# Attention, a cosine MLP and a gated MLP on one core: where side work stands within a step of the first stage

**Trace summary.** How to read it: one execution, slowest core, us unless ns; L and a number is a source line. 1 busy time by engine, 2 the same in 40 slices (tenths; PEclk the granted TensorE clock), 3 DMA queues, 4 the chain that set the end, 5 groups by cost and what they waited for, 6 DMA issues and landing times.

```text
span 1508.4 us, 22215 instructions
## 1 busy us (share of the span) xinstructions
PE 1449.0 (96%) x8400; PEld 1170.2 (78%) x8400; DVE 1055.1 (70%) x1712; ACT 676.4 (45%) x1130; POOL 0.7 (0%) x7
## 2 busy tenths in 40 slices
PE   7899999998998999989999989999999999999998
PEld 5778788876776877767777768887888888878887
DVE  6577766767776676766677765537797979757775
ACT  5566655556555555556555543311111111134442
POOL 0000000000000000000000000000000000000000
PEclk9999999999999999999999999999999999999999
DMA  8521111223323214232132235463252525868774
GB/s 300 189 85 56 54 38 56 91 77 114 111 93 107 99 51 166 79 113 92 71 119 103 99 143 195 168 215 120 101 186 99 194 98 195 289 218 276 245 248 140
DMA packets 91238, 207.10 MB, mean 137 GB/s; under 512 B 8944, under 2 KB 10992, under 8 KB 90352
## 3 DMA queue, kind: packets, MB, share of 16 engines
q1 hardware_dynamic: 86640, 195.07, 37.2%
q10 hardware_dynamic: 4480, 10.49, 1.9%
HBM read 121.63 MB, written 83.89 MB: 136 GB/s over the span
## 4 chain that ended last, share of the span: by engine, by line
PE 54%; DVE 23%; ACT 12%; issue 9%; DMA 1%; ACTq 0%; DVEq 0%; SPq 0%
PE banks L662 18%; PE banks L664 18%; PE banks L663 18%; DVE g_buf L1368 5%; DVE r_buf L1353 5%; DVE r_buf L1351 4%; ACT r_buf L1013 3%; ACT hidden_parts L949 3%; ACT x_raw L985 3%; DVE r_buf L1356 3%; DVE x_parts L1268 1%; DVE stats L1293 1%; DVE stats L1304 1%; DVE ready_unit L1268 1%; DVE raw L1378 1%
## 5 line engine op out<-in xcount | busy, mean ns | idle before, releaser
L662 PE MATMUL banks<-x_parts,weights 128*128 128x512 f32 x868 | 350.0, 403 | 18.5 <-DVE x_parts L1268 15.4
L663 PE MATMUL banks<-x_parts,weights 128*128 128x512 f32 x868 | 340.0, 392 | 0.0
L664 PE MATMUL banks<-x_parts,weights 128*128 128x512 f32 x868 | 340.0, 392 | 0.0
L662 PE MATMUL banks<-hidden_parts,weights 128*128 128x512 f32 x692 | 271.3, 392 | 0.2
L663 PE MATMUL banks<-hidden_parts,weights 128*128 128x512 f32 x692 | 270.2, 391 | 0.0
L664 PE MATMUL banks<-hidden_parts,weights 128*128 128x512 f32 x692 | 270.0, 390 | 0.0
L662 PEld LDWEIGHTS banks<-x_parts,weights 128*128 128x128 f32 x868 | 163.6, 188 | 67.1 <-DVE x_parts L1268 20.0
L1013 ACT ACTIVATE r_buf<-r_buf,half_pi 128x512 f32<-128x512 f32 x144 | 104.3, 724 | 231.3 <-DVE r_buf L1356 230.9
L664 PEld LDWEIGHTS banks<-x_parts,weights 128*128 128x128 f32 x868 | 163.7, 189 | 35.3
L663 PEld LDWEIGHTS banks<-x_parts,weights 128*128 128x128 f32 x868 | 164.1, 189 | 31.4
L1268 DVE TENSOR_TENSOR hidden_parts<-g_buf,hidden_parts 128x512 fp32r<-128x512 f32 x144 | 99.7, 692 | 107.5 <-ACT hidden_parts L949 107.5
(11 more groups left out here) (132 smaller groups left out, 1735.3 us busy)
## 6 DMA issues: line engine op xcount, KB each, us to landing
ready_weights<-ready_unit SPq DMA_DIRECT2D x48, 512.0 KB, 2.7
kq_buf<-kq SPq DMA_DIRECT2D x34, 512.0 KB, 4.7
weights<-ready_weights SPq DMA_DIRECT2D x32, 512.0 KB, 3.3
x_raw<-u_ops SPq DMA_DIRECT2D x56, 256.0 KB, 3.6
raw<-u_ops SPq DMA_DIRECT2D x56, 256.0 KB, 3.6
x_raw<-x_ops SPq DMA_DIRECT2D x19, 512.0 KB, 4.0
v_buf<-vT SPq DMA_DIRECT2D x34, 256.0 KB, 3.8
weights<-ready_weights ACTq DMA_DIRECT2D x16, 512.0 KB, 6.0
```

The lines of the kernel that those rows point to most:

```text
L662: nc.tensor.matmul(out, w_h, x_h, start=first, stop=False)
L663: nc.tensor.matmul(out, w_h, x_l, start=False, stop=False)
L664: return nc.tensor.matmul(out, w_l, x_h, start=False, stop=last)
```

**Old kernel.**

| what | us |
|---|---|
| median of 3 runs | 1511.04 (1507.51 to 1511.1) |
| the profiled execution's own time | 1510.23 |
| its span | 1508.4 |
| TensorE busy in the span | 1449.0 (96%) |
| VectorE busy | 1055.1 (70%) |
| ScalarE busy | 676.4 (45%) |
| TensorE busy from 151 to 300 us | 148.69 of 149 |
| TensorE busy from 300 to 500 us | 187.66 of 200 |
| TensorE busy from 500 to 700 us | 187.73 of 200 |
| TensorE busy from 700 to 890 us | 178.79 of 190 |
| TensorE busy from 890 to 1508 us | 610.49 of 618 |

**Reference program.**

```python
scores = scale * np.matmul(q_c, k_c.transpose(0, 1, 2, 4, 3))      # chunks of 64 tokens
scores = scores - np.max(scores, axis=-1, keepdims=True)
attn = np.exp(scores)
attn = attn / (np.sum(attn, axis=-1, keepdims=True) + 1e-09)
x = np.matmul(attn, v_c)                                           # 4608 tokens x 512
...
h = x @ w_in                                                       # 512 -> 2048
x2 = (h * np.cos(h)) @ w_out                                       # 2048 -> 512
a = x2 @ w1                                                        # 512 -> 1024
b = x2 @ w2
out = (a * b @ w3) @ w_out2                                        # 1024 -> 1024 -> 512
```

**Change tried.** In the first stage, a unit's high half goes from the end of a step on ScalarE to the place between counting turns and the sine, and its low half on VectorE from the end of a step to the place between the angle's reduction and the multiplication by the cosine. The weight sums and the sums of x2 go to between that multiplication and the low half of g. Each sum of x2 (128x1024) is cut into two of 128x512, at eight steps in place of four. The steps of the units and sums are changed, and the order of the stores with them. In the last group of the third stage, VectorE makes the low halves of the fourth stage's first four tiles between its additions; before, it made them after all of them.

```diff
--- before.py
+++ after.py
@@ -87,11 +87,12 @@
 GROUPS, UNITS = 6, 8
 UNIT = (A11, A12, A21, A22, S1, S3, S2, S4)
 UNIT_RAW = (0, 1, 2, 3, 3, 2, 0, 1)
-UNIT_AT = {2: 0, 3: 1, 6: 2, 7: 3, 10: 4, 11: 5, 12: 6, 14: 7}
-SUM_AT = {7: 0, 10: 1, 11: 2, 12: 3}
+UNIT_AT = {2: 0, 3: 1, 4: 2, 6: 3, 8: 4, 10: 5, 11: 6, 12: 7}
+SUM_AT = {6: 0, 7: 1, 9: 2, 10: 3}
 
 SUMS = ((3, 2, 3, ALU.add), (2, 0, 2, ALU.subtract), (0, 3, 0, ALU.subtract), (1, 1, 0, ALU.subtract))
-T_AT = {2: 0, 3: 1, 6: 2, 7: 3}
+
+T_AT = {1: 0, 2: 1, 3: 2, 4: 3, 5: 4, 8: 5, 11: 6, 12: 7}
 EVEN, ODD = "even", "odd"
 
 GROUPS3 = 2 * 4 * BLOCK_PAIRS
@@ -399,7 +400,7 @@
             def store_sum(t, n):
 
                 pair = (t - 3) // 2
-                sp.wait_ge(x2_sums, 4 * pair + n + 1)
+                sp.wait_ge(x2_sums, 8 * pair + 2 * n + 2)
                 if n == 0:
                     sp.dma_start(x2_pair_op(pair, T1), x2_even[:, 0:2, :]).then_inc(even_stored, 16)
                 elif n == 1:
@@ -437,20 +438,21 @@
                 load_v(t + 1, 1)
                 load_kq(t + 1, 2)
                 store_unit(ready_group, 1)
+                store_unit(ready_group, 2)
                 if odd:
                     store_sum(t, 1)
-                store_unit(ready_group, 2)
+                store_unit(ready_group, 3)
+                load_v(t + 1, 2)
+                load_kq(t + 1, 3)
+                store_unit(ready_group, 4)
                 if odd:
                     store_sum(t, 2)
-                load_v(t + 1, 2)
-                load_kq(t + 1, 3)
-                store_unit(ready_group, 3)
+                store_unit(ready_group, 5)
+                store_unit(ready_group, 6)
+                load_v(t + 1, 3)
+                store_unit(ready_group, 7)
                 if odd:
                     store_sum(t, 3)
-                store_unit(ready_group, 4)
-                load_v(t + 1, 3)
-                for u in range(5, UNITS):
-                    store_unit(ready_group, u)
 
             def load_ready(c):
 
@@ -1053,6 +1055,9 @@
                 for f in range(F1):
                     unit, step = (t + 1, f // 4), None if last else f % 4
                     count_turns(t, f)
+                    if parity and f in UNIT_AT:
+
+                        group_unit_hi(t, UNIT_AT[f])
                     if f == F1 - 1:
 
                         if last:
@@ -1089,8 +1094,6 @@
                             copy_x2(t - 1, x2_even)
                         else:
                             copy_x2(t - 1, out_st)
-                    if parity and f in UNIT_AT:
-                        group_unit_hi(t, UNIT_AT[f])
                 if parity:
 
                     act.wait_ge(unit_stored, 16 * UNITS * (t - 1))
@@ -1385,21 +1388,21 @@
 
             def x2_sum(t, q, n):
 
-                b11, b21 = x2_even[:, 0:2, :], x2_even[:, 2:4, :]
-                b12, b22 = out_st[:, 0:2, :], out_st[:, 2:4, :]
-                if n == 0:
+                k, before = n % 2, 8 * q - 8
+                b11, b21, b12, b22 = x2_even[:, k, :], x2_even[:, 2 + k, :], out_st[:, k, :], out_st[:, 2 + k, :]
+                if n < 2:
                     dve.wait_ge(x2_sb, KT * t)
                     dve.wait_ge(even_stored, 6 * 16 * q - 2 * 16)
                     nc.vector.tensor_tensor(b11, b12, b11, ALU.subtract).then_inc(x2_sums, 1)
-                elif n == 1:
-                    dve.wait_ge(x2_sums, 4 * q - 3)
+                elif n < 4:
+                    dve.wait_ge(x2_sums, before + k + 1)
                     nc.vector.tensor_tensor(b12, b22, b12, ALU.subtract).then_inc(x2_sums, 1)
-                elif n == 2:
-                    dve.wait_ge(x2_sums, 4 * q - 2)
+                elif n < 6:
+                    dve.wait_ge(x2_sums, before + k + 3)
                     dve.wait_ge(x2_stored, 16 * KT + 4 * 16 * q - 2 * 16)
                     nc.vector.tensor_tensor(b22, b22, b11, ALU.subtract).then_inc(x2_sums, 1)
                 else:
-                    dve.wait_ge(x2_sums, 4 * q - 1)
+                    dve.wait_ge(x2_sums, before + k + 5)
                     nc.vector.tensor_tensor(b21, b21, b22, ALU.subtract).then_inc(x2_sums, 1)
 
             def first_mlp(t, parity=None, q=None, last=False):
@@ -1412,18 +1415,20 @@
                         normalise(*unit)
                     if is0(t) and 3 <= f < F1 - 1:
                         weight_lo(place("w_out", f + 1))
+                    if parity and f in UNIT_AT:
+
+                        group_unit_lo(t, UNIT_AT[f])
                     times_cos(t, f)
+
+                    if parity == ODD and f in T_AT:
+                        x2_sum(t, q, T_AT[f])
+                    if parity and f in SUM_AT:
+                        group_sum(t, SUM_AT[f])
                     g_split_lo(t, f)
                     if f == F1 - 1 and not last:
                         x_lo_tile(t + 1, KT - 1)
                     if step == SCORE:
                         shift(*unit)
-                    if parity == ODD and f in T_AT:
-                        x2_sum(t, q, T_AT[f])
-                    if parity and f in UNIT_AT:
-                        group_unit_lo(t, UNIT_AT[f])
-                    if parity and f in SUM_AT:
-                        group_sum(t, SUM_AT[f])
 
             first_mlp(0)
             first_mlp(1)
@@ -1451,12 +1456,9 @@
             dve.wait_ge(g_lo, NB * F1)
             for f in range(F2):
                 a_times_b(f)
-                if f == 1:
-                    x2_sum(LAST + 1, BLOCK_PAIRS, 0)
-                    x2_sum(LAST + 1, BLOCK_PAIRS, 1)
-                if f == 2:
-                    x2_sum(LAST + 1, BLOCK_PAIRS, 2)
-                    x2_sum(LAST + 1, BLOCK_PAIRS, 3)
+                if f in (1, 2):
+                    for n in range(4 * f - 4, 4 * f):
+                        x2_sum(LAST + 1, BLOCK_PAIRS, n)
                 if f == 5:
                     data_split_lo(0)
                     data_split_lo(1)
@@ -1558,6 +1560,11 @@
                 dve.wait_ge(ut3_done, i + 1)
                 dve.wait_ge(ut2_done, i + 1)
                 nc.vector.tensor_tensor(a[2], a[1], res_b[3], ALU.subtract).then_inc(ut4_done, 1)
+
+            def tile_split_lo(e):
+
+                dve.wait_ge(tile_hi, e + 1)
+                split_lo(parts4[e % PARTS4][:, 1, :], raw4[e % RAW4], parts4_32[e % PARTS4][:, 0, :], tile_lo)
 
             for j in range(2):
                 dve.wait_ge(u_stored[j], 16 * F2 // 2)
@@ -1610,14 +1617,24 @@
                     add_c12(gr)
                     add_c21(gr)
                 else:
+
+                    last = gr == GROUPS3 - 1
                     add_u2(gr)
                     add_c11(gr)
                     u11(i)
+                    if last:
+                        tile_split_lo(0)
                     add_v(gr)
+                    if last:
+                        tile_split_lo(1)
                     add_c22(gr)
                     add_u3(gr)
+                    if last:
+                        tile_split_lo(2)
                     u22(i)
                     add_c12(gr)
+                    if last:
+                        tile_split_lo(3)
                     u12(i)
                     u_t1(i)
                     add_c21(gr)
@@ -1626,11 +1643,6 @@
                         u_t3(i)
                         u_t2(i)
                         u_t4(i)
-
-            def tile_split_lo(e):
-
-                dve.wait_ge(tile_hi, e + 1)
-                split_lo(parts4[e % PARTS4][:, 1, :], raw4[e % RAW4], parts4_32[e % PARTS4][:, 0, :], tile_lo)
 
             def add_y(e):
 
@@ -1672,9 +1684,9 @@
             for e in range(TILES4 + PARTS4):
                 if e >= PARTS4:
                     add_y(e - PARTS4)
-                if e < TILES4:
+                if 4 <= e < TILES4:
                     tile_split_lo(e)
-                if e == 3:
+                if e == 5:
                     u_t3(4 * BLOCK_PAIRS - 1)
                     u_t2(4 * BLOCK_PAIRS - 1)
                     u_t4(4 * BLOCK_PAIRS - 1)
```

**Forecast.** TensorE was taken to set the first stage's pace, idling where VectorE's series side work came late. Gains of 15, 11, 4 (clock) and 3 us (fourth stage) made 33 us, giving 1478 us, range 1464 to 1494.

**After the run.** Faster: a run takes 3.8% less time than it did.

The changed kernel takes 1451.61 us (median of 4 runs, 1451.31 to 1451.92); the kernel before took 1511.07 us beside it (1507.51 to 1512.47). The ratio is 0.9617, with a 95% interval of 0.9603 to 0.963: 3.8% faster. The forecast was 1478 us, 1464 to 1494, so the direction was right and the gain nearly twice what was said.

What follows compares the result with a forecast made beforehand.

Steps and rivals of the forecast that it cites:

- That TensorE keeps its pace until side work is mixed in, read from 151 to 300 us: First stage: without preparation work the kernel runs at TensorE's pace, TensorE being busy 148.69 of 149 us.
- That TensorE is idle for some 36 us because VectorE is late: From 300 to 890 us: TensorE idles about 36 us, nearly all waiting for VectorE's softmax results and split x tiles.
- That nearly all side work fits the two holes of about 0.8 us: VectorE's chain: low halves fit the wait for the cosine, sums the wait for g's high half, one per step.
- I count 15 us back of the 17.9, 11 of the 15.0: First stage, TensorE's waits: 15 us regained from softmax results, 11 from x tiles at block ends; the loop's turn remains.
- The sum itself, 30 us for the first stage including 4 of clock: First stage: gains of 15 us from softmax waits, 11 from x tile waits and 4 from TensorE's clock.
- the 26 us counted: First stage: the labelled TensorE waits expected back, 15 us for softmax results and 11 for x tiles.
- That clock term: TensorE at about nine tenths of its clock in a few stretches behind gaps; 4 us to regain.
- That taking the last unit from step 14 to step 12, ahead of the block's end, helps: First stage blocks: the last unit comes ahead of the block's end; no size of its own was given.
- 3 us at the start of the fourth stage: Fourth stage's start: 3 of the 3.3 us there come back.
- The way to slower, a store of a unit holding the sine on ScalarE: ScalarE waits for a unit's store, holding the chain some 3 us in several steps per block: 1522 us; slower: chance 0.03.

**Why the prediction had the direction right and the size wrong.**

The main cause: in the six blocks with side work VectorE's chain set the pace, because units (pieces of split weights) and sums stood behind the chain, in series; put into the chain's holes, its two waits for ScalarE in each step, they cost almost nothing. With all side work put back to the end of its step and everything else of the change left, the kernel took 1501.9 us beside 1506.7 us of the kernel before (the change itself: 0.9617 of it, 1449 us), and the six blocks 624.1 us, as before the change (622.9 us), against 573.0 us with the work in the holes. With the sums alone put back, on VectorE only, it took 1472.2 us, with the units alone 1478.6 us; how much of the units' part is VectorE's low half in series and how much ScalarE's high half being late stays open.

- *That TensorE keeps its pace until side work is mixed in, read from 151 to 300 us* was right in substance, but that stretch is not without side work: it reaches into block 2, which begins at 263.4 us and has side work. Block 1, without any, shows it: 95.00 us busy of 95.10.
- *That TensorE is idle for some 36 us because VectorE is late* was right. The waits for softmax results, 17.9 us, and for x tiles, 15.0 us, fell to zero and 0.7 us in the loop blocks.
- *That nearly all side work fits the two holes of about 0.8 us* was right: in a step of block 3 after the change 0.19 and 0.16 us of them are left, the multiplication by the cosine starts no later, and over the six blocks VectorE's two waits fell by 59.9 us, beside some 57.6 us of side work.
- *"I count 15 us back of the 17.9, 11 of the 15.0"* was too little: 17.9 and 14.3 us came back. The 4 us of the 15.0 were set aside for the loop's turn, which costs 1.5 us in all.
- *The sum itself, 30 us for the first stage including 4 of clock*, is the step that failed. It took TensorE's idle time, with a little for the clock, as all that could be had, and put what a wait costs inside TensorE's busy time at nothing. The blocks show otherwise: one without side work takes 95.1 us, so six cost 570.6 us at TensorE's pace, and they took 622.9 us. 52.3 us were there to be had, and 49.9 us came. The waits that the profile labels account for 32.9 us of these (35.3 us before, 2.4 after). Another 17 us stood within busy time. They can be read from the starts of the products, shown here from the kernel before (start, duration, idle before):

```profile
419.68 0.39 PE L663 MATMUL banks<-hidden_parts,weights 128*128 128x512 f32 x1
419.90 0.39 PE L664 MATMUL banks<-hidden_parts,weights 128*128 128x512 f32 x1
421.01 0.50 PE L662 MATMUL banks<-x_parts,weights 128*128 128x512 f32 x1 [0.72 <-DVE g_buf L1368]
...
468.94 0.75 PE L662 MATMUL banks<-x_parts,weights 128*128 128x512 f32 x1 [2.08 <-DVE x_parts L1268]
469.49 0.63 PE L663 MATMUL banks<-x_parts,weights 128*128 128x512 f32 x1
469.92 0.63 PE L664 MATMUL banks<-x_parts,weights 128*128 128x512 f32 x1
```

  Products that follow one another start 0.227 us apart but are drawn 0.39 us long. A stall that shows 0.72 us of idle time puts 1.11 us between two starts, 0.88 us more than usual; one under 0.16 us shows no idle time at all. The Trainium skill ("Perfetto Trace Analysis", Tensor Engine Instruction) says that a matmul's end is computed by the profiler, not observed; these rows agree, with 0.39 us drawn where the next start comes 0.227 us later. The products of the six blocks are the same in both kernels, in the same order, so their starts can be compared one by one. At the labelled waits the kernel before lost 35.7 us, 3 us more than the difference in idle time shown there. Behind four of the waits products start 0.43 us apart, nearly twice 0.227, with a granted clock of 0.50: 23 such products cost 4.8 us, and none are left after. That clock term was put at 4 us, about right. The remaining 9.3 us are delays too short for a label: 45 products start 0.10 to 0.24 us later than the same ones after, 7.1 us together, and smaller delays make 2.2 us. By the trace's semaphores 28 of the 45 had just been released by VectorE, so most of this is VectorE's lateness too. Of the 20 us by which 30 us fell short, 9.3 are thus these short delays, 7 are labelled waits that came back beyond the 26 us counted, 3 are hidden by the drawn ends, and 1 is the clock.
- *That taking the last unit from step 14 to step 12, ahead of the block's end, helps* was not borne out: with the old steps and the old order of stores, but the new places within the step, the kernel took 1452.8 us, the same as the change within the intervals.
- *3 us at the start of the fourth stage* was too little: with the low halves of its first four tiles made late again the kernel took 1458.0 us, 5.4 us more in the trace and 6.6 us by the ratios. The wait of 3.3 us was counted, the slower products behind it (7 of them, 1.4 us) were not.
- *The way to slower, a store of a unit holding the sine on ScalarE*, is a real mechanism: in the loop blocks of the kernel before the profile shows no such wait, in the changed kernel ScalarE waits 13.6 us for these stores, at most 1.6 us at a time, and the blocks take 95.2 to 96.2 us all the same. With the low halves alone moved to the end of the step it waited 76.2 us, up to 5.7 us at a time, and the kernel took 1504.5 us beside 1508.7 us of the kernel before, so that almost the whole gain was gone; the 1522 us that the prediction gave this case follow from none of its rows.

**What to carry to other kernels.**

An engine that is busy for 70% of the time can set the pace when its work is an in-order chain with waits inside: put independent work into those waits, cut to their length, rather than behind the chain. Size the gain from the period of the stretch against the same stretch without the extra work (95.1 against 102 to 106 us here), not from the idle time of the engine that waits. When a piece that frees a buffer moves, move every half of it: a high half moved early with its low half left late cost about as much as the whole change had gained (1504.5 us).

**What the runs showed of the hardware that was not expected.**

- TensorE's granted clock fell behind some waits and not behind others of the same length. In the six blocks of the kernel before it fell to 0.50 (1.2 of 2.4 GHz) for about 3 us at 469.0, 557.8, 766.0 and 885.4 us, at waits of 2.08, 1.85, 1.86 and 2.93 us; behind 2.08 us, products started 0.43 us apart, and the mean over 470 to 480 us was 0.88. Behind waits of 2.91 us at 364.6 us and 1.85 us at 453.6 us it stayed at 1.00. What tells them apart was not settled. Behind the 3.3 us wait ahead of the fourth stage it fell too, for about 3 us, and the first few products behind that wait were still at full pace.
- VectorE had only some 1 to 2 us to spare per block, by the estimate from the sums put back (even blocks grew by 1.3 us for four operations of 0.6 us, odd ones by 5 us for twelve), although in the changed kernel it waits 41.7 us over the six blocks for the next h tile. Sums in series turned into TensorE waits at the blocks' ends (9.8 us for x tiles, with the sums at the ends of steps). Why its waits do not all serve as spare time was not settled.
- VectorE operations of 128x512 are drawn 0.69 us long, but the next one starts after 0.60 us where nothing holds it, and after 0.71 to 0.73 us where it needs the result (the angle's operations after, at 414.59, 415.30 and 416.03 us). A sum of 128x1024 is drawn 1.22 us long, and the next operation starts 1.14 us behind it where it does not wait (383.45 to 384.59 us before). Cutting such a sum in two therefore costs some 0.06 us (2 x 0.60 less 1.14), and a half fits a hole of 0.76 us.
